# First batch's values: half of them loaded for all pairs at once, the other half added by GpSimd's accumulating transfers

## The chip, the cores and the metric

One core of a Trainium2 chip runs the whole program. The time is device microseconds of one execution. Engines are named TensorE (PE in the profile, PEld for its weight loads), VectorE (DVE), ScalarE (ACT), GpSimd (POOL) and SyncE (SP). SyncE, ScalarE and GpSimd also issue transfers (SPq, ACTq, POOLq).

## The reference

An attention block feeds two feed-forward blocks. Only the attention's pooled half matters for the change.

```python
factor = 4; Sd = S // factor            # S = 576, so 144 pooled positions
q_d = q.reshape(B, H, Sd, factor, D).mean(axis=3)    # k_d and v_d in the same way
out_up = np.repeat(sm_attn(q_d, k_d, v_d), factor, axis=2)
mask = np.abs(pos[:, None] - pos[None, :]) < factor
out_local = softmax(where(mask, q k^T / sqrt(D), -1e9)) @ v
x = out_up + out_local                  # B=4, H=8, D=64 -> 2304 tokens x 512
h = x @ w_in;  x = where(h > 0, h, exp(min(h, 0)) - 1) @ w_out      # 512 -> 2048 -> 512
out = (silu(x @ w_gate) * (x @ w_val)) @ w_out2                     # 512 -> 1536 -> 512
```

## The kernel before, in words

Everything is float32. A matrix product of the two feed-forward blocks is done as three products of a high part and a low part (`three_passes`, L570 to L574); ScalarE rounds to get the high part and VectorE subtracts to get the low one, for weights (L1104, L793) and for activations.

The attention is cut into 48 units: a unit `u` is one pair of heads (`pair_of`, 4 pairs) and 192 queries of a batch. Each unit goes through `pe_scores` (L489), a masked maximum on VectorE (L750), exponentials on ScalarE (L1053), `dve_normalise` (L762), `pe_transposes` (L516), a copy out of PSUM by ScalarE (`act_copies`, L1064), `pe_outputs` (L524) and `dve_output` (L774), whose sum is split into `x_hl` by L1074 and L787. `pe_outputs` first multiplies the probabilities with the windows of values (L536, 12 products), then adds the pooled part into other columns of the same bank.

Units 0 to 3 are the prologue: batch 0, first 192 queries, pairs 0 to 3. They run before the first feed-forward product (`pe_hidden`, L576) and their order is written out by hand on each engine (L691 to L712 for TensorE, L970 to L993 for VectorE, L1187 to L1210 for ScalarE, L1325 for GpSimd, L1453 for SyncE). Each engine works strictly in that order. TensorE also runs `pe_filler` (L484), products of zeros that nobody reads.

The pooled values of batch 0 come from `v_raw`, which holds all four tokens of each pooled row, for four pairs. SyncE loads it pair by pair (`load_vraw`, four transfers a pair: 48, 24, 24 and 48 partitions with 2,048 bytes in a row) between the windows (`load_vwin`). Pair 1 is summed by GpSimd first (`pool_pool_v`: six additions of halves, L1289, then three folds into `v_pool`, L1293) and used by `pe_outputs(1)` through L558, 12 products. Pairs 0, 2 and 3 (`SUMMED_BY_PRODUCT`) are summed by TensorE: `pe_outputs` multiplies each of the four tokens by itself (L546, 48 products), and GpSimd sums them afterwards for units 4 to 11 of the same batch, waiting for `outputs_done`.

GpSimd's order is: constants and zeroed rows, `pool_pool_k(2)`, `pool_pool_k(3)` (pooled keys of units 2 and 3, which wait for their queries and keys together on one semaphore), `pool_pool_v` four times, then for batches 1 to 3 `pool_add_rows`, which loads one token of each pooled row for all pairs (L1305) and adds the other three by accumulating transfers (L1307, four transfers a token: 48, 24, 24 and 48 partitions, 512 bytes in a row).

Keys and windows of the prologue are loaded by SyncE, its queries by ScalarE (`load_q`, two transfers a unit). Weight pieces (256 KB, `load_piece_a`, L1374) follow on SyncE; from piece number `ALIASED` = 20 on they land where `v_raw` and the other tiles of the prologue lie, and so wait for them.

## Time and profile before

| what | us |
|---|---|
| runs | 972.29, 973.19, 2401.41 |
| median of the runs | 973.19 |
| profiled execution, its own time | 974.45 |
| its span in the trace | 972.6 |
| TensorE busy in the span | 964.2 (99%) |
| first feed-forward product starts | 25.59 |

The span is what the trace covers; the execution's own time is 1.85 us longer. The third run stands apart from the other two and from the profiled execution, and is left out of every comparison. A line such as L546 is a line of the kernel before. In the chain of waits each piece is what the next one waited for. "x48" is a count of instructions merged into one row. In brackets stands the idle time of the engine before a row and what ended it.

### The profile page before, as it was taken

What the parts mean: (1) busy time and instruction counts of PE and PEld (TensorE: products, weight loads), DVE (VectorE), ACT (ScalarE), POOL (GpSimd) and SP (SyncE); (2) the same over time, 40 slices, a digit from 0 to 9 for tenths busy, and PEclk for the clock granted to TensorE, in tenths of its full rate; (3) what the DMA queues carried; (4) which work ended last, traced back from release to release, by engine and by line L of the source; (5) the groups of instructions that cost most, each with busy time, mean ns of one, the idle gap of its engine ahead of it and who ended that gap; (6) DMA issues with size and microseconds to landing.
All of it is one profiled execution on the core that took longest, in us unless ns stands there. A gap on an engine that the chain in (4) does not pass through costs nothing.

```text
span 972.6 us, 20170 instructions
## 1 busy us (share of the span) xinstructions
PE 964.2 (99%) x7916; PEld 912.4 (94%) x7917; DVE 604.1 (62%) x1364; ACT 385.2 (40%) x1027; POOL 163.0 (17%) x210
## 2 busy tenths in 40 slices
PE   8999999999999999999999999999999999999998
PEld 5989999999999999999999999999999999999998
DVE  7687656566555566555348884634749946667552
ACT  5576544335334434434325623232324521322221
POOL 7304420004000000000006930000008910000000
PEclk9799999999999999999999999999999999999999
DMA  9534531116111211110132301112023132120202
GB/s 248 181 122 97 115 56 55 27 49 129 27 29 36 75 45 37 60 28 17 36 128 81 104 14 43 54 45 66 1 87 114 64 107 88 44 87 23 88 10 78
DMA packets 55661, 67.88 MB, mean 70 GB/s; under 512 B 6760, under 2 KB 37832, under 8 KB 55568
## 3 DMA queue, kind: packets, MB, share of 16 engines
q1 hardware_dynamic: 48112, 62.67, 20.6%
q0 software_dynamic: 6816, 3.55, 2.7%
q8 instruction: 63, 1.03, 0.4%
q10 hardware_dynamic: 640, 0.39, 0.2%
q14 instruction: 30, 0.25, 0.1%
HBM read 52.42 MB, written 14.16 MB: 68 GB/s over the span
## 4 chain that ended last, share of the span: by engine, by line
PE 94%; ACT 3%; DVE 2%; DMA 1%; issue 0%; ACTq 0%; DVEq 0%
PE bank L572 29%; PE bank L573 28%; PE bank L574 28%; PE bank L536 2%; PE bank L500 2%; PE bank L521 2%; PE bank L558 1%; PE bank L512 1%; ACT weights L1104 1%; DMA q_sb<-qT 1%; PE bank L546 1%; ACT prob L1060 1%; PE bank L487 0%; DVE g_sb L818 0%; ACT g_sb L1093 0%
## 5 line engine op out<-in xcount | busy, mean ns | idle before, releaser
L574 PE MATMUL bank<-x_hl,gv_hl 128*128 128x256 f32 x768 | 217.8, 284 | 0.0
L573 PE MATMUL bank<-x_hl,gv_hl 128*128 128x256 f32 x768 | 217.8, 284 | 0.0
L572 PE MATMUL bank<-x_hl,gv_hl 128*128 128x256 f32 x768 | 217.7, 283 | 0.0
L572 PE MATMUL bank<-x_hl,weights 128*128 128x384 f32 (+1 forms) x448 | 149.1, 333 | 1.5 <-DVE weights L793 1.4
L573 PEld LDWEIGHTS bank<-x_hl,gv_hl 128*128 128x128 f32 x768 | 147.6, 192 | 0.9
L572 PEld LDWEIGHTS bank<-x_hl,gv_hl 128*128 128x128 f32 x768 | 147.6, 192 | 0.9
L572 PE MATMUL bank<-g_hl,weights 128*128 128x384 f32 (+1 forms) x448 | 147.8, 330 | 0.0
L574 PEld LDWEIGHTS bank<-x_hl,gv_hl 128*128 128x128 f32 x768 | 147.6, 192 | 0.0
L1314 POOL TENSOR_TENSOR gv_hl<-gv_raw,gv_hl 128x256 fp32r<-128x256 f32 x84 | 72.5, 898 | 447.9 <-ACT gv_hl L1110 447.9
L573 PE MATMUL bank<-x_hl,weights 128*128 128x384 f32 (+1 forms) x448 | 145.2, 324 | 0.0
L574 PE MATMUL bank<-x_hl,weights 128*128 128x384 f32 (+1 forms) x448 | 145.0, 324 | 0.0
L574 PE MATMUL bank<-g_hl,weights 128*128 128x384 f32 (+1 forms) x448 | 143.5, 320 | 0.0
L573 PE MATMUL bank<-g_hl,weights 128*128 128x384 f32 (+1 forms) x448 | 143.4, 320 | 0.0
L820 DVE TENSOR_SCALAR g_sb<-g_sb 128x384 f32<-128x384 f32 x80 | 30.4, 380 | 107.0 <-ACT g_sb L1095 107.0
L572 PEld LDWEIGHTS bank<-g_hl,weights 128*128 128x128 f32 x448 | 84.6, 189 | 8.6 <-issue 8.1
L572 PEld LDWEIGHTS bank<-x_hl,weights 128*128 128x128 f32 x448 | 86.4, 193 | 3.1 <-DVE weights L793 2.6
L572 PE MATMUL bank<-u_hl,w_hl 128*128 128x512 f32 (+1 forms) x240 | 88.7, 370 | 0.0
L573 PE MATMUL bank<-u_hl,w_hl 128*128 128x512 f32 (+1 forms) x240 | 88.7, 370 | 0.0
L574 PE MATMUL bank<-u_hl,w_hl 128*128 128x512 f32 (+1 forms) x240 | 88.4, 368 | 0.0
L573 PEld LDWEIGHTS bank<-x_hl,weights 128*128 128x128 f32 x448 | 86.6, 193 | 0.0
L574 PEld LDWEIGHTS bank<-x_hl,weights 128*128 128x128 f32 x448 | 86.4, 193 | 0.0
L573 PEld LDWEIGHTS bank<-g_hl,weights 128*128 128x128 f32 x448 | 84.8, 189 | 0.0
(127 smaller groups left out, 1605.7 us busy)
## 6 DMA issues: line engine op xcount, KB each, us to landing
landing<-w SPq DMA_DIRECT2D x32, 256.0 KB, 4.7
x_raw<-yT_scratch SPq DMA_DIRECT2D x14, 512.0 KB, 4.4
v_win<-v_windows SPq DMA_DIRECT2D x46, 105.0 KB
q_sb<-qT SPq DMA_DIRECT2D x88, 48.0 KB, 2.3
partT_scratch<-out_sb SPq DMA_DIRECT2D x16, 256.0 KB, 2.2
out_sb<-partT_scratch SPq DMA_DIRECT2D x4, 1024.0 KB, 5.1
outT<-out_sb SPq DMA_DIRECT2D x16, 256.0 KB, 2.0
k_sb<-kT SPq DMA_DIRECT2D x14, 288.0 KB, 3.5
```

The lines of the kernel that those rows point to most:

```text
L500: nc.tensor.matmul(x[rows, t * WIN:(t + 1) * WIN], q[:, half, t * QT:(t + 1) * QT], k[:, k0:k0 + WIN], start=True, stop=True)
L512: mm = nc.tensor.matmul(x[rows, LOC:SCORES], q_pool[:, u % 2, half, :], k_pool[:, p, :], start=True, stop=True)
L521: mm = nc.tensor.transpose(x[0:CHUNK, t * P:(t + 1) * P], prob(u)[:, t * CHUNK:(t + 1) * CHUNK], ident[:, :])
L536: nc.tensor.matmul(y[cols, t * QT:(t + 1) * QT], v[:, t, cols], pT[:, t * P + half * QT:t * P + (half + 1) * QT], start=True, stop=True)
L546: mm = nc.tensor.matmul(y[cols, GROUP:GROUP + PQ], v_raw[:, p, c, r, cols], pT[0:PK, at:at + PQ], start=(c == 0 and r == 0), stop=(c == TI ...
L558: mm = nc.tensor.matmul(y[cols, GROUP:GROUP + PQ], v_pool[:, a % 2, p, c, cols], pT[:, at:at + PQ], start=(c == 0), stop=(c == TILES - 1))
L572: nc.tensor.matmul(out, w_hi, x_hi, start=first, stop=False)
L573: nc.tensor.matmul(out, w_hi, x_lo, start=False, stop=False)
L574: return nc.tensor.matmul(out, w_lo, x_hi, start=False, stop=last)
L820: nc.vector.tensor_scalar(g, g, 1.0, -1.0, ALU.min, ALU.add).then_inc(t_done, 1)
L1060: op = nc.scalar.activation(e, e, ACT.Exp, bias=neg_max[:, r, t:t + 1], scale=SCALE, accum_out=row_sum[:, r, t:t + 1])
L1314: nc.gpsimd.tensor_tensor(gv_hl[2 * p + j][:, 1, w, :], gv_raw[2 * p + j][:, w, :], gv_hl[2 * p + j][:, 0, w, :].bitcast(F32), ALU.subtrac ...
```

## The change

`v_raw` (four tokens) becomes `v_half` (two tokens). SyncE loads tokens 0 and 1 of every pooled row for all four pairs at once, in four transfers (`load_halves`), before the windows and the pieces. GpSimd then waits for them and adds tokens 2 and 3 of all pairs by four accumulating transfers (`pool_add_halves`, after `pool_pool_k(3)`). Then it folds each pair's two rows with three additions (`pool_pool_v` without its six first additions), in the order 1, 2, 3, 0. Only unit 0 is still summed by products (24 in place of 48); units 2 and 3 now use `v_pool`, 12 products each. `pe_transposes(1)` goes ahead of `pe_outputs(0)`. The queries of unit 2 are issued by SyncE after the four keys. Pieces from number 20 on also wait for `outputs_done` of the prologue.

```diff
--- before.py
+++ after.py
@@ -178,8 +178,8 @@
 
 
 
-ORDER_V = [1, 0, 2, 3]
-SUMMED_BY_PRODUCT = (0, 2, 3)
+ORDER_V = [1, 2, 3, 0]
+SUMMED_BY_PRODUCT = (0,)
 
 
 
@@ -285,7 +285,7 @@
         q_first = first("q_first", [P, 2, 2, GROUP], F32)
         k_first = first("k_first", [P, 2, SEQ], F32)
         v_win_first = first("v_win_first", [CHUNK, 2, TILES, P], F32)
-        v_raw = first("v_raw", [PK, PAIRS, TILES, POOL, P], F32)
+        v_half = first("v_half", [PK, PAIRS, TILES, 2, P], F32)
         prob_first = first("prob_first", [P, PROLOGUE, PROBS], F32)
         probT_first = first("probT_first", [CHUNK, 2, LOCT], F32)
         band = first("band", [P, BANDW], F32)
@@ -348,8 +348,8 @@
         qk_first_loaded = [sem(f"qk_first_loaded{j}") for j in range(2)]
         vwin_loaded = [sem(f"vwin_loaded{j}") for j in range(2)]
         vwin_first_loaded = [sem(f"vwin_first_loaded{j}") for j in range(2)]
-        v_raw_loaded = [sem(f"v_raw_loaded{p}") for p in range(PAIRS)]
-        v_half_sums, v_pooled, v_rows_added = sem("v_half_sums"), sem("v_pooled"), sem("v_rows_added")
+        v_half_loaded, v_half_added = sem("v_half_loaded"), sem("v_half_added")
+        v_pooled, v_rows_added = sem("v_pooled"), sem("v_rows_added")
         piece_loaded = [sem(f"piece_loaded{j}") for j in range(LOADS)]
         w_hi_done, w_lo_done = sem("w_hi_done"), sem("w_lo_done")
 
@@ -537,14 +537,14 @@
                                      pT[:, t * P + half * QT:t * P + (half + 1) * QT], start=True, stop=True)
             if u in SUMMED_BY_PRODUCT:
 
-                pe.wait_ge(v_raw_loaded[p], 64)
+                pe.wait_ge(v_half_added, 64)
                 for c in range(TILES):
-                    for r in range(POOL):
+                    for r in range(2):
                         for half in range(2):
                             cols = slice(DH * half, DH * half + DH)
                             at = c * P + half * QT
-                            mm = nc.tensor.matmul(y[cols, GROUP:GROUP + PQ], v_raw[:, p, c, r, cols], pT[0:PK, at:at + PQ],
-                                                  start=(c == 0 and r == 0), stop=(c == TILES - 1 and r == POOL - 1))
+                            mm = nc.tensor.matmul(y[cols, GROUP:GROUP + PQ], v_half[:, p, c, r, cols], pT[0:PK, at:at + PQ],
+                                                  start=(c == 0 and r == 0), stop=(c == TILES - 1 and r == 1))
                 mm.then_inc(outputs_done, 1)
                 return
             if a == 0:
@@ -697,8 +697,8 @@
             pe_filler(pe, 5)
             pe_transposes(pe, 0)
             pe_filler(pe, 3)
+            pe_transposes(pe, 1)
             pe_outputs(pe, 0)
-            pe_transposes(pe, 1)
             pe_transposes(pe, 2)
             pe_outputs(pe, 1)
             pe_transposes(pe, 3)
@@ -1174,8 +1174,9 @@
 
         @block.scalar
         def _(act):
-            for u in range(PROLOGUE):
-                load_q(act, u)
+            load_q(act, 0)
+            load_q(act, 1)
+            load_q(act, 3)
             act.wait_ge(pool_step, 5)
             for half in range(2):
                 rows = slice(QT * half, QT * half + QT)
@@ -1276,19 +1277,20 @@
             nc.gpsimd.tensor_tensor(k_pool[:, pair_of(u), :], k_halves[:, :, 0], k_halves[:, :, 1],
                                     ALU.add).then_inc(k_late_pooled, 1)
 
+        def pool_add_halves(pool):
+
+            pool.wait_ge(v_half_loaded, 64)
+            for c in range(TILES):
+                for to, h, rows in pooled_rows(c):
+                    pool.dma_start(v_half[to, :, c, :, :], v_rows[0, :, rows, h, 2:POOL, :].rearrange("p k r d -> k p r d"),
+                                   accum_op=ALU.add).then_inc(v_half_added, 16)
+
         def pool_pool_v(pool, i):
-
             p = ORDER_V[i]
-            pool.wait_ge(v_raw_loaded[p], 64)
-            if p in SUMMED_BY_PRODUCT:
-                pool.wait_ge(outputs_done, p + 1)
-            x = v_raw[:, p, :, :, :]
-            for c in range(TILES):
-                for h in range(2):
-                    cols = slice(DH * h, DH * h + DH)
-                    nc.gpsimd.tensor_tensor(x[:, c, 0:2, cols], x[:, c, 0:2, cols], x[:, c, 2:4, cols], ALU.add).then_inc(v_half_sums, 1)
-            pool.wait_ge(zero_rows_set, 3)
-            pool.wait_ge(v_half_sums, 2 * TILES * (i + 1))
+            if i == 0:
+                pool.wait_ge(v_half_added, 64)
+                pool.wait_ge(zero_rows_set, 3)
+            x = v_half[:, p, :, :, :]
             for c in range(TILES):
                 add = nc.gpsimd.tensor_tensor(v_pool[0:PK, 0, p, c, :], x[:, c, 0, :], x[:, c, 1, :], ALU.add)
             add.then_inc(v_pooled, 1)
@@ -1339,6 +1341,7 @@
             nc.gpsimd.memset(v_pool[:, :, :, :, :], 0.0).then_inc(zero_rows_set, 1)
             for u in range(2, PROLOGUE):
                 pool_pool_k(pool, u)
+            pool_add_halves(pool)
             for i in range(PAIRS):
                 pool_pool_v(pool, i)
             for a in range(1, BATCH):
@@ -1366,10 +1369,11 @@
             sp.wait_ge(zero_rows_set, 2)
             sp.dma_start(vwin_home(u)[PK:CHUNK, :, :], v_windows[a, row, p, :, at:at + TILES, :]).then_inc(done, 16)
 
-        def load_vraw(sp, p):
+        def load_halves(sp):
             for c in range(TILES):
                 for to, h, rows in pooled_rows(c):
-                    sp.dma_start(v_raw[to, p, c, :, :], v_rows[0, p, rows, h, :, :]).then_inc(v_raw_loaded[p], 16)
+                    sp.dma_start(v_half[to, :, c, :, :],
+                                 v_rows[0, :, rows, h, 0:2, :].rearrange("p k r d -> k p r d")).then_inc(v_half_loaded, 16)
 
         def load_piece_a(sp, i):
             n = ORDER_A[i]
@@ -1377,6 +1381,7 @@
             if n >= ALIASED:
                 sp.wait_ge(k_late_pooled, 2)
                 sp.wait_ge(v_pooled, PAIRS)
+                sp.wait_ge(outputs_done, PROLOGUE)
             sp.dma_start(raw(n), w1[n // 2] if n % 2 == 0 else w2[n // 2]).then_inc(piece_loaded[i % LOADS], 16)
 
         def wait_room(sp, h, p, at, size):
@@ -1454,15 +1459,13 @@
         def _(sp):
             for u in range(PROLOGUE):
                 load_k(sp, u)
+            load_q(sp, 2)
+            load_halves(sp)
             load_vwin(sp, 0)
-            load_vraw(sp, 0)
             load_vwin(sp, 1)
-            load_vraw(sp, 1)
             load_vwin(sp, 2)
-            load_vraw(sp, 2)
             load_piece_a(sp, 0)
             load_vwin(sp, 3)
-            load_vraw(sp, 3)
             load_piece_a(sp, 1)
             load_piece_a(sp, 2)
             load_piece_a(sp, 3)
```

## Rows read from the trace of the kernel before

**Rows 1.** Page, parts 1 and 2: TensorE's busy time, its granted clock by slice

```profile
PE 964.2 (99%) x7916; PEld 912.4 (94%) x7917; DVE 604.1 (62%) x1364; ACT 385.2 (40%) x1027; POOL 163.0 (17%) x210
...
PEclk9799999999999999999999999999999999999999
```

**Rows 2.** Chain that ended last, 0 to 45 us: start, us, what

```profile
2.62 5.79 DMA q_sb<-qT
...
8.45 0.59 PE bank L500 x12
...
16.32 0.57 PE bank L536 x12
16.89 1.53 PE bank L546 x48
...
20.13 0.34 PE bank L558 x12
...
21.44 1.72 PE bank L546 x48
...
23.65 2.01 PE bank L546 x48
25.66 0.46 PE bank L572
...
31.02 0.90 PE bank L500 x12
...
34.94 0.12 PE bank L574
```

**Rows 3.** Stretches 12 to 85 us: busy per engine, PEclk, DMA share, GB/s

```profile
12.00:16.00 4.00, 3.93 (x35) 1.84 (x29) 3.86 (x14) 3.40 (x19) 3.19 (x8) 1.00 1.02 229
16.30:20.40 4.10, 3.74 (x91) 3.35 (x91) 3.89 (x14) 2.99 (x12) 3.19 (x7) 1.00 1.01 268
20.40:24.50 4.10, 4.10 (x109) 3.68 (x107) 3.50 (x9) 2.26 (x6) 3.96 (x9) 1.00 1.00 345
24.50:34.70 10.20, 10.20 (x75) 9.55 (x72) 6.58 (x14) 4.66 (x12) 8.48 (x17) 0.50 0.53 152
...
34.70:85.00 50.30, 48.21 (x528) 45.42 (x528) 39.20 (x114) 36.44 (x121) 3.67 (x6) 1.00 0.42 132
```

**Rows 4.** Timeline, GpSimd, 11 to 24 us: start, us, engine, line, tile

```profile
11.28 0.87 POOL L1274 TENSOR_TENSOR k_halves<-k_first 128x144 f32<-128x144 f32 x2 [0.34 <-DMA q_first<-qT]
...
12.23 0.42 POOL L1276 TENSOR_TENSOR k_pool<-k_halves 128x144 f32<-128x144 f32 x1
...
13.38 2.73 POOL L1289 TENSOR_TENSOR v_raw<-v_raw 48x128 f32<-48x128 f32 x6 [0.73 <-DMA v_raw<-v_rows]
...
16.25 1.41 POOL L1293 TENSOR_TENSOR v_pool<-v_raw 48x128 f32<-48x128 f32 x3
...
21.57 2.12 POOL L1293 TENSOR_TENSOR v_pool<-v_raw 48x128 f32<-48x128 f32 x3
```

**Rows 5.** Timeline, transfers issued by ScalarE and SyncE, 3 to 9 us

```profile
3.26 2.56 ACTq L474 DMA_DIRECT2D q_first<-qT  x4
...
6.99 1.59 SPq L1372 DMA_DIRECT2D v_raw<-v_rows  x4
```

**Rows 6.** Timeline, GpSimd's accumulating transfers of later batches

```profile
83.93 3.98 POOL L1307 DMA_DIRECT2D v_pool<-v_rows  x4 [2.87 <-DMA v_pool<-v_rows]
92.34 3.84 POOL L1307 DMA_DIRECT2D v_pool<-v_rows  x4 [4.44 <-DMA v_pool<-v_rows]
...
235.57 3.83 POOL L1307 DMA_DIRECT2D v_pool<-v_rows  x4 [2.30 <-DMA v_pool<-v_rows]
```

**Rows 7.** Timeline, VectorE, 16.8 to 20.2 us

```profile
16.86 0.51 DVE L772 TENSOR_SCALAR prob_first<-prob_first,row_inv 128x144 f32<-128x144 f32 x1
...
18.71 0.36 DVE L781 TENSOR_TENSOR x_raw<-bank,o_pool 128x192 f32<-128x192 f32 x1
...
19.68 0.51 DVE L772 TENSOR_SCALAR prob_first<-prob_first,row_inv 128x144 f32<-128x144 f32 x1
```

## The prediction, made before the change was run

> **What bounds the kernel now.** I read the page first. TensorE is busy 964.2 of 972.6 us [rows 1], so what counts is when TensorE reaches its long run of feed-forward products and whether it is ever without work behind that. The clock line shows one dip, in the second of the 40 slices [rows 1]. Next I read the chain of waits over the first 45 us, since the whole change lies there. It hangs on a query transfer until 8.41 us, then runs almost without a break through TensorE's scores, fillers, transposes and outputs until the first feed-forward product at 25.66 us [rows 2]. Three blocks of 48 products with `v_raw` stand in it: 1.53, 1.72 and 2.01 us [rows 2]. Then the stretches: from 24.5 to 34.7 us TensorE has 0.50 of its clock (1.2 in place of 2.4 GHz), and from 34.7 to 85 us it is busy 48.21 of 50.3 us, so some 2.1 us at most are idle there [rows 3]. The transfer engines are full (share 1.00 to 1.02) from 12 to 24.5 us [rows 3]. Last, GpSimd's timeline, which carries the new work [rows 4, 6].
>
> So a microsecond won or lost before 25.66 us moves the end by about a microsecond, and what happens off TensorE counts only as far as TensorE waits for it. Everything that changes lies in some 35 us of 973. The largest plausible effect is a few microseconds.
>
> **The change part by part.**
>
> *Products removed.* Unit 0 keeps 24 of 48 products: half of 1.53 us, 0.77 us less [rows 2]. Units 2 and 3 lose 48 each (1.72 + 2.01 us) and get the 12 products with `v_pool` that unit 1 has (0.34 us each) [rows 2]: 3.73 - 0.68 = 3.05 us less. Together TensorE has 3.8 us less to do. That is the most the change can win here, if nobody has to be waited for.
>
> *Loads.* The queries of unit 3 were waited for by GpSimd until 11.28 us [rows 4]. They were the last two of four transfers that ScalarE issued from 3.26 to 5.82 us [rows 5]. Now they are issued half that block earlier, 1.3 us, and those of unit 2 go through SyncE, past which the values, windows and pieces are moved back by two issues (half of the four of ScalarE: 1.3 us). TensorE does not wait for either before, so on its path this is worth 0 (bounds -0.5 to +0.5 us: the transfer that ended at 8.41 us keeps its place on ScalarE's queue, but what it competes with changes a little). GpSimd can be done with the keys between 12.65 us (12.23 + 0.42) and 1.3 us less, 11.35 [rows 4].
>
> *When the first halves are there.* The second pair of `v_raw`, issued by 8.58 us [rows 5], landed at about 13.38 us [rows 4]. Before that SyncE had issued four keys, two pairs and two windows: 1,152 + 576 + 210 = 1,940 KB. The halves are complete behind four keys, 48 KB of one unit's queries (96 KB in the two transfers as issued) and 576 KB, some 1,820 KB. 120 KB less at the stretch's 229 GB/s [rows 3] is 0.5 us, so 12.8 us. I take 12.7 for GpSimd's start (bounds 11.4, the keys, and 13.4, as before).
>
> *The accumulating transfers.* The trace has them for later batches: four issues take 3.84 to 3.98 us, and the last lands 2.30 to 4.44 us after that [rows 6]. So a batch costs 6.1 to 8.4 us. Here each has the same partitions and rows, but twice the bytes. I take the upper end, 8.4, because the transfer engines are full here, while their share was 0.42 in the stretch to 85 us, in which the later batches begin [rows 3]. The sums are then in place at 12.7 + 8.4 = 21.1 us. Low end 11.4 + 6.1 = 17.5. High end 13.4 + 8.4 and the extra 288 KB at half the stretch's 268 GB/s [rows 3], 2.1 us: 23.9.
>
> One rule speaks to this place. The Trainium skill, DMA: Bandwidth & Descriptors, section "Queues, rings and completion order", says that each transfer engine takes turns between the queues that have work. By it the sums need not stand behind the pieces that SyncE has queued already, and the 8.4 us would hold; if they did stand behind four pieces (1 MB), the high end would be passed. No row of before shows accumulating transfers beside a full queue.
>
> *The wait that is added.* `pe_transposes(1)` now stands first and needs the normalised unit 1, which was ready at 17.37 us [rows 7]. Where it began its window products before, at 16.32 us [rows 2], it now waits 1.0 us for that. With 0.5 us of transposes (my estimate: 3 products beside 12 that take 0.57) and 0.57 of window products [rows 2], it is at the wait for the sums at about 18.4 us. It then stands until 21.1: 2.7 us. Behind it on TensorE stand `pe_transposes(2)` and everything else. VectorE's `dve_output(0)` waits for unit 0, and with it, in VectorE's order, the normalisation of unit 3; ScalarE's copy of unit 2 and `x_hl` wait too. GpSimd folds beside it.
>
> *After the sums (T = 21.1 us).* TensorE's own work: 0.77 (rest of unit 0), two transposes of 0.5, three outputs of 0.57 + 0.34 [rows 2]: 4.5 us, so not before T + 4.5. VectorE: unit 0's output ended 0.65 us after TensorE's [rows 2, 7] and the normalisation of unit 3 was ready 1.12 us later (19.07 to 20.19) [rows 7]: T + 2.6, transposed by T + 3.1, copied half a microsecond later. GpSimd: three folds a pair take 1.41 to 2.12 us [rows 4]; the third pair is ready at T + 4.2 to T + 6.4. I take 1.8 us a pair, near the middle: T + 5.4. Unit 3's 12 products (0.34) follow: T + 5.8 = 26.9 us. GpSimd is the latest of the three. Before, it was 25.66. **So the first feed-forward product is 1.2 us later**: 3.8 us of work is gone; 1.0 us of waiting for unit 1, 2.7 for the transfers and 1.3 (5.8 - 4.5) for the folds have come in its place.
>
> *What VectorE has left then.* It has fallen behind by the same wait: outputs 1 to 3, their low parts and three weight pieces stand in its order (nine instruction groups of 0.36 to 1.12 us by rows 7, some 6 us from T + 2.6 on). The low part of unit 3 comes at about T + 8.9. TensorE wants it after 15 products of the first two steps. At the low clock, 24 products took 31.02 - 25.66 = 5.36 us, 0.22 us each [rows 2], so it gets there at T + 9.1: no stall. At full clock (0.12 us each [rows 2]) it would get there at T + 7.6 and stand for 1.3 us.
>
> *The clock.* Before, TensorE was never idle for long from 16.3 to 24.5 us (7.84 of 8.2 us busy, with small products) and still lost half its clock for the 10.2 us behind it [rows 3]. Now less of that work is there and 3.7 us of idle time before 21.1. I take it that the low stretch is still there and covers the same 9 us of feed-forward products: nothing changes. From each microsecond of low clock under full work hangs half a microsecond. The Trainium skill, TensorE: Matmul & The Clock Gate, section "What's actually happening", says that low is the state of rest and that activity releases it. By it an idle stretch would bring the low clock sooner or keep it longer, which is the third rival below. That the clock fell while TensorE was nearly always busy shows that its busy share does not tell it.
>
> *Off the path.* GpSimd loses 24 first additions (2.73 us a pair [rows 4]), but it was busy only 3.67 of the 50.3 us behind them [rows 3]. Pieces from number 20 on wait for `v_pool` of all pairs, which is there at about T + 7.2 = 28 us; before, GpSimd summed until near the end of the stretch to 34.7 us (8.48 of 10.2 busy [rows 3]), so no price. The three folds of pair 0, which TensorE doesn't wait for in the prologue, cost nothing either.
>
> **Sum.** -3.8 + 1.0 + 2.7 + 1.3 = +1.2 us against the profiled execution's own 974.45 us (972.6 of span and 1.85 around it): 975.65. The median of the runs is 973.19, 1.26 below that execution, so I forecast 973.19 + 1.2 = 974.4 us.
>
> **The rivals.**
>
> *Slower: issuing is slowed by VectorE.* The mechanism is GpSimd's issue of the four transfers between 12.7 and 17 us, while VectorE is busy 3.86 of 4 us [rows 3]. The same folds took 1.41 us once and 2.12 another time [rows 4], a factor of 1.5, so GpSimd does lose time beside VectorE. With that factor 3.9 us of issue become 5.9, T is 23.1, and the first product is 3.2 us late: 976.4 us. It decides from any stretching over 1.1 on, since TensorE waits already. Against it: in later batches the four issues took between 3.83 and 3.98 us [rows 6]. The Trainium skill, SBUF — State Buffer, section "Who interferes with whom", says that VectorE in some forms of copy and `tensor_scalar` locks GpSimd out, which would hit the writing of transfer descriptors; it speaks for this rival, and the rows of later batches, with VectorE at work too, against.
>
> *Faster: the sums come early.* With T at or below 18.4 us (bounds 17.5 to 23.9) TensorE doesn't wait for transfers. The folds then still set T + 5.8 = 24.2: 1.5 us less, 971.7 us. For it: the batch's low end of 6.1 us. Against: the full transfer engines.
>
> *The clock is low for longer.* If idleness brings it sooner or keeps it 4 us longer under full work: +2.0 on top of 1.2, 976.4 us.
>
> *The clock is low for less of the products, or the dip falls earlier.* If the same 10.2 us began at 20.4 us, they would end at 30.6. Under full work some 40 products would run at 0.12 in place of 0.22 us, 4 us less, of which 1.3 us are lost in the wait for VectorE: 974.4 - 2.7 = 971.7 us.
>
> *The change does nothing of note:* the wait and the removed products cancel exactly; that is inside the forecast.
>
> **How the numbers follow.** Forecast 0.42. Slow issue 0.2. Longer low clock 0.12. Shorter or earlier low clock 0.16. Early sums 0.1. The range takes in all of these: from the two faster ones (971.7) less the 1.0 us by which the runs shown differ, 970.7, to the sums at their high end of 23.9 and a longer low clock together (2.8 + 1.2 + 2.0 = 6.0 over 973.19, 979.2), which I cut to 978.7. About what a measurement can tell from no change is 2%, 19.5 us, five times the largest term here. Only something the trace doesn't show at all (a first accumulating transfer that takes many microseconds to start, a second dip of the clock) would reach that: faster 0.01, same 0.96, slower 0.03.
>
> **What would show it.** In the profile after: `v_half`'s four accumulating issues on GpSimd begin at 12 to 13.4 us and take 3.9 us (5.9 by the slow-issue rival); GpSimd's first fold begins near 21 us; TensorE's idle time ahead of the 24 products with `v_half` is near 2.7 us; L558's three blocks of 12 stand behind folds; the first feed-forward product starts near 26.9 us; the stretch with clock 0.50 is some 10 us long and ends at 34 to 36 us. From 45 us on both traces should differ by a constant. I am wrong if the first product starts at 24 or at 29 us, or if the low stretch is much longer, shorter or absent, or if TensorE's idle time from 35 to 85 us grows by more than a microsecond.

## The result and the profile after

The changed kernel takes 980.85 us (median of 5 runs, 978.63 to 981.13); before takes 972.29 us beside it (median of 5, one of which took 2401.41 us and is left out of the ratio). The ratio is 1.0087, 95% interval 1.0071 to 1.0103. It is 8.6 us slower, within 2%. The forecast was 974.4 us and the range ended at 978.7, so the measured time lies outside it.

From the page of the profiled execution (979.9 us): its first line and parts 1 and 2.

```profile
span 978.1 us, 19952 instructions
...
PE 960.6 (98%) x7820; PEld 907.8 (93%) x7821; DVE 601.8 (62%) x1364; ACT 385.0 (39%) x1027; POOL 154.1 (16%) x190
...
PEclk9899999999999999999999999999999999999999
```

TensorE is busy 960.6 us in place of 964.2 [rows 1], and the span is 5.5 us longer. The 3.6 us are near the 3.8 of removed products only by chance: busy time also grows when the clock is low. The kernel with the queries alone (below), which has every product of before, was profiled at full clock and is busy 960.6 us too. The chain of waits over the first 50 us (start, us, what):

```profile
5.72 6.62 DMA v_half<-v_rows
...
12.65 1.43 POOL v_half L1285 x2
...
14.62 11.88 DMA v_half<-v_rows
...
26.55 1.52 PE bank L546 x24
28.06 0.82 PE bank L521 x3
...
29.72 0.61 PE bank L558 x12
...
36.74 0.33 PE bank L572
```

Where before had TensorE's work almost without a break from 8.45 to 25.66 us [rows 2], one transfer now holds the chain for 11.88 us: the third of the four sums. TensorE's timeline, with the 24 products of unit 0 and the first feed-forward product, and then GpSimd's show the same:

```profile
16.18 0.57 PE L536 MATMUL bank<-probT_first,v_win 118*64 118x64 f32 x12
26.55 1.52 PE L546 MATMUL bank<-probT_first,v_half 48*64 48x48 f32 x24 [9.80 <-DMA v_half<-v_rows]
...
33.77 0.36 PE L572 MATMUL bank<-x_hl,weights 128*128 128x192 f32 x1
```

```profile
12.65 4.05 POOL L1285 DMA_DIRECT2D v_half<-v_rows  x4 [0.85 <-DMA v_half<-v_rows]
26.57 3.46 POOL L1295 TENSOR_TENSOR v_pool<-v_half 48x128 f32<-48x128 f32 x8 [9.87 <-DMA v_half<-v_rows]
```

The four sums are issued in 4.05 us from 12.65 us, nearly as forecast (3.9 from 12.7). The last one lands 9.8 us after that, at 26.5 us. The later batches needed 2.30 to 4.44 us [rows 6]. The same stretches as in [rows 3] (columns: busy us and count of TensorE, its weight loads, VectorE, ScalarE, GpSimd, then the granted clock, the share of the transfer engines, GB/s):

```profile
16.30:20.40 4.10, 0.45 (x12) 0.31 (x12) 0.21 (x1) 1.00 (x4) 0.41 (x1) 0.95 1.15 265
20.40:24.50 4.10, 0.00 (x0) 0.00 (x0) 0.00 (x0) 0.00 (x0) 0.00 (x0) 0.50 1.09 250
24.50:34.70 10.20, 8.14 (x108) 7.05 (x108) 5.82 (x16) 3.38 (x8) 5.68 (x12) 0.55 0.43 139
34.70:85.00 50.30, 47.84 (x529) 44.69 (x530) 39.00 (x109) 37.03 (x119) 1.03 (x2) 1.00 0.43 126
```

From 16.8 to 26.5 us TensorE stands, from 20.4 to 24.5 us no engine has any work, and the transfer engines are full (share 1.09 to 1.15). TensorE's clock is at half from 20 to 33.6 us, hence over the second part of the wait and the outputs, and full when the first feed-forward product starts at 33.77 us. Behind 34.7 us the two traces are alike.

### The profile page after: what moved, and what is told of

Same layout as the page of the kernel before. It is cut to its first block, busy times and chain, and to the rows that moved or that the text cites. A ratio compares the mean times of both kernels' runs of the same rounds, so it can differ in the third digit from the quotient of the medians.

```text
span 978.1 us, 19952 instructions
## 1 busy us (share of the span) xinstructions
PE 960.6 (98%) x7820; PEld 907.8 (93%) x7821; DVE 601.8 (62%) x1364; ACT 385.0 (39%) x1027; POOL 154.1 (16%) x190
## 4 chain that ended last, share of the span: by engine, by line
PE 91%; ACT 3%; DVE 2%; DMA 2%; issue 1%; SPq 0%; POOL 0%; DVEq 0%; ACTq 0%
PE bank L572 28%; PE bank L573 28%; PE bank L574 28%; PE bank L536 2%; DMA v_half<-v_rows 2%; PE bank L521 2%; PE bank L500 1%; PE bank L558 1%; ACT weights L1104 1%; PE bank L512 1%; ACT prob L1060 1%; DVE weights L793 1%; ACT g_sb L1093 0%; DVE g_sb L818 0%; ACT g_sb L1091 0%
## 5 line engine op out<-in xcount | busy, mean ns | idle before, releaser
L572 PE MATMUL bank<-x_hl,weights 128*128 128x384 f32 (+1 forms) x448 | 147.3, 329 | 2.5 <-DVE weights L793 1.7
L573 PE MATMUL bank<-x_hl,weights 128*128 128x384 f32 (+1 forms) x448 | 143.4, 320 | 0.0
L574 PE MATMUL bank<-x_hl,weights 128*128 128x384 f32 (+1 forms) x448 | 143.2, 320 | 0.0
L572 PEld LDWEIGHTS bank<-x_hl,weights 128*128 128x128 f32 x448 | 84.6, 189 | 4.2 <-DVE weights L793 2.9
L573 PEld LDWEIGHTS bank<-x_hl,weights 128*128 128x128 f32 x448 | 84.8, 189 | 0.0
L574 PEld LDWEIGHTS bank<-x_hl,weights 128*128 128x128 f32 x448 | 84.7, 189 | 0.0
```

What stands on the lines that cost most here:

```text
L572: nc.tensor.matmul(out, w_hi, x_hi, start=first, stop=False)
L573: nc.tensor.matmul(out, w_hi, x_lo, start=False, stop=False)
L574: return nc.tensor.matmul(out, w_lo, x_hi, start=False, stop=last)
```

## Experiments

Ratios are to the kernel before, run on the same chip beside each. In the short diffs, lines that stay are left out. One thing has to be known to read the times: the kernel before doesn't always have the same clock. Of its 35 executions beside the kernels with the order, the queries or half the products alone, 20 had a mean granted clock of 1.000 (median 970.71 us) and 15 less (973.38 us). The profiled execution of before, 974.45 us, is one of the latter.

### Which traffic the sums wait for

**Pieces held.** SyncE waits for the sums before it issues pieces 1 and on.

```diff
             load_vwin(sp, 3)
+            sp.wait_ge(v_half_added, 64)
             load_piece_a(sp, 1)
```

> SyncE holds pieces 1 on and the next queries and keys back until the sums are in. Theory Q (the sums share full transfer engines with what SyncE has queued behind the values: ten pieces, 2.6 MB, and two units' queries and keys by 16.3 us): the last sum lands 2.3 to 4.5 us after the last issue in place of 9.8, so near 20 us, the first feed-forward product starts near 27 us in place of 33.8, and the time falls by 4 to 7 us, to 974 to 977. Theory R (an accumulating transfer of this size is slow by itself): still 8 us or more after the last issue, and the time stays or grows, since the pieces now come late too.

Measured: 973.91 us (7 runs), ratio 1.0026 (1.0005 to 1.0047). GpSimd's timeline, then the parts of the two queues in the transfers from 13 us until the sums were in, first of this kernel (13 to 21 us), then of the changed one (13 to 27 us). q0 is GpSimd's queue, q1 SyncE's; columns are packets, MB and share of the 16 engines' time.

```profile
13.21 4.01 POOL L1285 DMA_DIRECT2D v_half<-v_rows  x4
20.55 5.68 POOL L1295 TENSOR_TENSOR v_pool<-v_half 48x128 f32<-48x128 f32 x12 [3.32 <-DMA v_half<-v_rows]
```

```profile
q0 software_dynamic: 704, 0.59, 53.5%
q1 hardware_dynamic: 139, 0.19, 9.1%
```

```profile
q1 hardware_dynamic: 2003, 2.88, 71.7%
q0 software_dynamic: 704, 0.59, 26.7%
```

The same 704 packets and 0.59 MB of sums land 3.3 us after the last issue (17.22 to 20.5) when 0.19 MB go beside them, and 9.8 us after it when 2.88 MB do. Theory Q holds: the landing, the first feed-forward product (27.01 us) and the time came as it said. The time is 6.9 us below that of the changed kernel, 5.9 us by the two ratios.

**Plain writes, half the bytes, and some pieces let through.** The first takes `accum_op` away, so that tokens 2 and 3 overwrite tokens 0 and 1; the second adds token 2 alone and leaves out token 3; the third puts the wait of the held kernel three pieces later.

```diff
-  v_rows[0, :, rows, h, 2:POOL, :]..., accum_op=ALU.add)
+  v_rows[0, :, rows, h, 2:POOL, :]...)
```
```diff
-  pool.dma_start(v_half[to, :, c, :, :], v_rows[0, :, rows, h, 2:POOL, :]...
+  pool.dma_start(v_half[to, :, c, 0, :], v_rows[0, :, rows, h, 2, :]...
```
```diff
             load_piece_a(sp, 3)
+            sp.wait_ge(v_half_added, 64)
             load_qk(sp, 4)
```

> GpSimd's four transfers write tokens 2 and 3 over tokens 0 and 1 and do not add them (so two of the four tokens are left out of the pooled values). Theory Q: nothing to do with adding, the last one still lands 8 to 10 us after the last issue. Theory R: it lands 3 to 5 us after it, and issuing takes less (2.4 to 2.6 us in place of 4.05).

> Only token 2 is added, in 512-byte rows as in the later batches (token 3 is left out). If the bytes or a row's length set the landing: half, 5 us after the last issue, first feed-forward product 4 to 5 us earlier. Theory Q with the two queues taking turns in packets: the number of rows is the same, so the landing stays within 2 us of 9.8.

> SyncE lets pieces 1 to 3 (786 KB) through and holds back only what follows, the next queries and keys and pieces 4 to 9. Theory Q: the landing goes with what is queued beside the sums, so it comes between the two, 5 to 8 us after the last issue (3.3 with all held, 9.8 with none). If only the later part matters: 3.3 again.

Measured (the three kernels of this group ran once each):

| kernel | last issue to landing | time |
|---|---|---|
| changed kernel | 9.8 us | 979.9 (profiled) |
| plain writes | 8.4 us | 977.48 |
| half the bytes | 7.4 us | 978.29 |
| pieces 1 to 3 let through | 4.7 us | 974.58 |
| pieces held | 3.3 us | 973.91 (median) |

GpSimd's timeline with plain writes:

```profile
13.22 2.60 POOL L1285 DMA_DIRECT2D v_half<-v_rows  x4
24.19 5.68 POOL L1294 TENSOR_TENSOR v_pool<-v_half 48x128 f32<-48x128 f32 x12 [8.37 <-DMA v_half<-v_rows]
```

Adding makes issuing longer (4.05 in place of 2.60 us) and costs little at the landing: 8.4 of 9.8 us are there without it. So theory R, which fell with the held pieces already, gets no support here either. Half the bytes gave 2.4 us back, half of what a landing set by bytes alone would have given; it lies just outside the 2 us that I had put on theory Q. With pieces 1 to 3 (786 KB) let through it is 4.7 us, just under the 5 to 8 us expected; so in this one trace most of the delay comes from what is queued later, pieces 4 to 9 and two units' queries and keys.

### What the wait does to the clock

**Filled wait.** 40 filler products between unit 0's window products and the wait.

```diff
+                pe_filler(pe, 40)
                 pe.wait_ge(v_half_added, 64)
```

> 40 filler products (8.6 us) stand on TensorE in the wait for the sums. The wait still ends near 26.5 us. If idleness brought the low clock at 20 us, it now stays at full through the wait, unit 0's 24 products take 0.8 us in place of 1.5, and the seven microseconds from there to the first feed-forward product shrink to about 6. If the clock falls later instead, over the feed-forward products, the time grows by 2 to 4 us. With no link between idleness and clock the low stretch stays at 20 to 33.5 us.

Measured: 980.68 us (4 runs), 1.0101 (1.0086 to 1.0116), so the same as the changed kernel. Its stretches (columns as above):

```profile
20.00:21.00 1.00, 1.00 (x7) 0.44 (x5) 0.00 (x0) 0.00 (x0) 0.00 (x0) 1.00 1.17 280
28.00:33.00 5.00, 2.93 (x57) 2.57 (x57) 4.40 (x11) 2.54 (x6) 3.91 (x7) 1.00 0.69 227
34.00:35.00 1.00, 1.00 (x7) 0.80 (x5) 0.57 (x3) 0.76 (x2) 0.00 (x0) 0.60 0.00 0
36.00:44.00 8.00, 8.00 (x48) 7.45 (x48) 5.24 (x15) 5.00 (x16) 0.00 (x0) 0.50 0.47 139
```

TensorE's timeline:

```profile
30.58 0.36 PE L573 MATMUL bank<-x_hl,weights 128*128 128x192 f32 x1
...
33.14 0.33 PE L573 MATMUL bank<-x_hl,weights 128*128 128x192 f32 x1 [1.66 <-DVE x_hl L788]
```

With TensorE at work the clock is still full at 20 to 33 us, where the idle kernel has half of it. Each of unit 0's 24 products takes 218 ns in place of 303, and the first feed-forward product starts 3.2 us earlier (30.58 for 33.77). But then TensorE stands 1.66 us for a low part of VectorE, and the low stretch comes later, from 34.2 to 44.4 us, and lies on the feed-forward products. What was won at the outputs is lost at these two places. The time did not grow by the 2 to 4 us expected for this case.

**Held and filled.** The held kernel with 12 fillers in the same place.

```diff
+                pe_filler(pe, 12)
                 pe.wait_ge(v_half_added, 64)
```

> Held pieces, and 12 filler products (2.6 us) in what is left of the wait. If the idle wait is what brings the low clock at 19.6 us, the clock stays at full there, and the time falls by 1 to 2 us against the held kernel (973.9) if it does not fall later, or rises by 1 to 3 if the low stretch moves on to the feed-forward products, as it did with 40 fillers.

Measured: 974.46 us (6 runs), 1.0035 (1.0023 to 1.0047): no gain, and no loss of 1 to 3 us either, though the low stretch of the trace (27.7 to 34.5 us) lies on the feed-forward products. Two of the six executions had a mean clock of 1.000 and took 974.45 and 974.67 us, as long as the others. So here the clock was not what held it. This was the first sign that something else stands close behind TensorE. Its trace, with a clock of 0.996, has TensorE waiting 1.6 us for VectorE's low part of the activations.

### What the folds cost

**Held, no folds awaited.**

```diff
-SUMMED_BY_PRODUCT = (0,)
+SUMMED_BY_PRODUCT = (0, 2, 3)
```

> The kernel with held pieces, and units 2 and 3 take their pooled values by 24 products each from the summed halves, as unit 0 does, so TensorE waits for one pair's fold and not for three. Theory F (GpSimd's folds set the pace behind the sums): the 7 us between the start of unit 0's 24 products and the first feed-forward product shrink by 1 us or more in spite of 24 more products (0.03 to 0.06 us each), and the time falls by 0.5 to 1.5 us. Rival (TensorE's own work at the low clock and VectorE's normalisation set it): they grow by 0.5 to 1 us.

Measured: 977.11 us (4 runs), 1.0054 (1.0037 to 1.0071), 3.2 us slower than held with folds. From the start of unit 0's 24 products to the first feed-forward product it is 9.1 us (20.96 to 30.10), held with folds 6.5 us (20.52 to 27.01). That is 2.6 us more, where the rival had 0.5 to 1. Each block of 24 products of units 2 and 3 took 1.52 us at the low clock, and the low stretch was twice as long (13.7 us, held with folds 6.8), so the 3.2 us are not all theirs: the one execution of the four with a mean clock of 0.996 took 973.77 us, as long as held with folds; the three near 977.1 had 0.993. Theory F falls: taking two of three folds away gained nothing, and in neither kernel does the trace show TensorE waiting for one.

### What the removed products are worth

**Pair 0 whole.** Held pieces. Unit 0 takes all four tokens of pair 0 by 48 products and doesn't wait; only pairs 1 to 3 are loaded as halves and summed by transfers. Not shown in the short diff: `pe_outputs(0)` stands ahead of `pe_transposes(1)` again, as before, and a `load_vraw` loads pair 0 behind the first windows.

```diff
-ORDER_V = [1, 2, 3, 0]
-SUMMED_BY_PRODUCT = (0,)
+ORDER_V = [2, 3, 1, 0]
+SUMMED_BY_PRODUCT = (0, 1)
-                pe.wait_ge(v_half_added, 64)
+                if u == 0:
+                    pe.wait_ge(v_raw_loaded, 64)
+                else:
+                    pe.wait_ge(v_half_added, 64)
+                n, x = (POOL, v_raw[:, :, :, :]) if u == 0 else (2, v_half[:, p - 1, :, :, :])
```

> Held pieces; pair 0 is loaded whole (288 KB) and unit 0 takes 48 products as before, without waiting for the sums; only pairs 1 to 3 are loaded as halves and summed by transfers; unit 1 takes 24 products, units 2 and 3 wait for folds of their own pairs, which come first. Unit 0, its output on VectorE and the normalisation of unit 3 then stand ahead of the wait. The sums land near 20 us, the first feed-forward product starts near 24 us (25.7 in the profile of before). If the start there sets the end, the time is 969 to 971, a little below before; if the low clock falls on the feed-forward products, 972 to 974.

Measured: 975.48 us (4 runs), 1.0046 (1.0029 to 1.0063). The start of the feed-forward products was met, but not the time: neither the 969 to 971 us nor the 972 to 974 us for a low clock. TensorE's timeline, and its longest wait from 23 us on:

```profile
23.53 0.36 PE L578 MATMUL bank<-x_hl,weights 128*128 128x192 f32 x1
...
26.54 0.33 PE L578 MATMUL bank<-x_hl,weights 128*128 128x192 f32 x1 [2.10 <-DVE x_hl L793]
...
29.07 0.50 PE L578 MATMUL bank<-x_hl,weights 128*128 128x192 f32 x1 [0.97 <-DVE x_hl L793]
```

```profile
PE bank L578 <- DVE x_hl L793: 3.1, 2, 2.1
```

The first product starts at 23.53 us, 2.1 us before that of the profiled kernel before. Then TensorE stands 2.10 and 0.97 us for the low parts of units 2 and 3 (L793 there is L787 before). VectorE hadn't become faster. The low clock of this trace begins later, at 28.1 us.

**Parts of the change alone, and half the products.** Three edits of the kernel before: unit 1's transposes ahead of unit 0's outputs; unit 2's queries issued by SyncE; units 0, 2 and 3 multiply two of four tokens.

```diff
-            pe_outputs(pe, 0)
             pe_transposes(pe, 1)
+            pe_outputs(pe, 0)
             pe_transposes(pe, 2)
```
```diff
-            for u in range(PROLOGUE):
-                load_q(act, u)
+            load_q(act, 0)
+            load_q(act, 1)
+            load_q(act, 3)
...
                 load_k(sp, u)
+            load_q(sp, 2)
             load_vwin(sp, 0)
```
```diff
-                    for r in range(POOL):
+                    for r in range(2):
```

> The kernel before with the transposes of unit 1 ahead of unit 0's outputs, and nothing else of the change. The prediction priced this at 1.0 us of waiting for unit 1's normalisation on TensorE. If TensorE's order sets the end: 0.5 to 1.5 us slower than before. If VectorE's and ScalarE's work behind it sets the end: within 0.5 us.

> The kernel before with unit 2's queries issued by SyncE after the keys, and nothing else. GpSimd's pooled keys come 1 us earlier, as in the changed kernel, windows and values are issued 1.4 us later. Priced at 0: within 0.5 us of before.

> The kernel before in which units 0, 2 and 3 multiply only two of the four tokens (24 products each in place of 48, so half of the pooled values is left out for them), with no wait added. This is what removing products is worth when nobody is waited for. By the prediction's sum (TensorE's own work is the path): 72 products less at 0.032 to 0.042 us, 2.3 to 2.7 us faster. By the theory formed on the kernel with pair 0 whole (VectorE's low parts of units 2 and 3 come next, and TensorE waits for them): under 1 us faster, or slower if the thinner work brings the low clock.

| kernel | median, runs | ratio (interval) |
|---|---|---|
| order alone | 973.67, 12 | 1.0032 (1.0013 to 1.0052) |
| queries alone | 971.49, 12 | 0.9999 (0.9987 to 1.0012) |
| half the products | 971.59, 11 | 0.9999 (0.9987 to 1.0010) |

The order alone costs 2.5 us: at a clock of 1.000 its six executions have a median of 972.06, 1.3 us above before's 970.71; of the six others one took 974.04 and five 977.3 to 979.6, 3.9 us or more above before's 973.38. The queries alone cost nothing, as forecast. And removing 72 products without any wait is worth nothing in the median. By clock: at 1.000 it is 970.76 us (4 executions) against 970.71 (20), below it 971.72 (7) against 973.38 (15). So at full clock nothing was gained; under a low clock there may be a gain, which seven executions with clocks from 0.993 to 0.998 don't show for sure. VectorE's timeline, rows of its output of unit 1 (L781) and its low part of unit 3 (L787), first with the queries alone (all products; profiled without a low stretch), then with half the products, then in the changed kernel:

```profile
19.99 0.36 DVE L781 TENSOR_TENSOR x_raw<-bank,o_pool 128x192 f32<-128x192 f32 x1
...
25.81 0.36 DVE L787 TENSOR_TENSOR x_hl<-x_raw,x_hl 128x192 fp32r<-128x192 f32 x1 [0.43 <-ACT x_hl L1074]
```

```profile
20.41 0.36 DVE L781 TENSOR_TENSOR x_raw<-bank,o_pool 128x192 f32<-128x192 f32 x1
...
26.29 0.50 DVE L787 TENSOR_TENSOR x_hl<-x_raw,x_hl 128x192 fp32r<-128x192 f32 x1 [0.43 <-ACT x_hl L1074]
```

```profile
30.82 0.36 DVE L781 TENSOR_TENSOR x_raw<-bank,o_pool 128x192 f32<-128x192 f32 x1
...
36.23 0.36 DVE L787 TENSOR_TENSOR x_hl<-x_raw,x_hl 128x192 fp32r<-128x192 f32 x1 [0.43 <-ACT x_hl L1074]
```

From the one to the end of the other it is 6.2, 6.4 and 5.8 us, whatever TensorE has to do. TensorE with the queries alone, then with half the products:

```profile
24.06 0.36 PE L572 MATMUL bank<-x_hl,weights 128*128 128x192 f32 x1
...
26.05 0.27 PE L574 MATMUL bank<-x_hl,weights 128*128 128x192 f32 x1
26.32 0.33 PE L572 MATMUL bank<-x_hl,weights 128*128 128x192 f32 x1
```

```profile
23.00 0.36 PE L572 MATMUL bank<-x_hl,weights 128*128 128x192 f32 x1
...
24.53 0.33 PE L572 MATMUL bank<-x_hl,weights 128*128 128x192 f32 x1 [0.62 <-DVE x_hl L787]
...
26.93 0.33 PE L572 MATMUL bank<-x_hl,weights 128*128 128x192 f32 x1 [0.84 <-DVE x_hl L787]
```

With all products, TensorE is level with VectorE: its 18th feed-forward product starts at 26.05 us and takes 0.11 us of its time, to 26.16 us, and the low part of unit 3, which the 19th needs, is ready at 26.17. With half of them it starts 1.1 us earlier (23.00 for 24.06, though unit 1's scores start 0.25 us later in that trace) and then waits 0.62 and 0.84 us for L787, which is more than it had won.

**Taking VectorE's pieces out of the way.** The same new order of VectorE in three kernels: half the products; pair 0 whole (once with four fillers ahead of the third chunk of the first step, once without); and before itself.

```diff
             dve_x_low(dve, 1)
-            dve_weight_low(dve, 1)
             dve_output(dve, 2)
+            dve_weight_low(dve, 1)
             dve_x_low(dve, 2)
-            dve_weight_low(dve, 2)
             dve_output(dve, 3)
             dve_x_low(dve, 3)
+            dve_weight_low(dve, 2)
```

> The kernel before with half the products of units 0, 2 and 3 (half of their pooled values left out), and VectorE's second weight piece behind unit 2's output and its third behind unit 3's low part. Theory V (VectorE's train from unit 1's output to unit 3's low part, some 6 us in a fixed order, is the second bound that hides the removed products): with the two pieces out of its way the low part of unit 3 comes 1 to 1.5 us earlier, and the time is now 0.5 to 1.5 us below before, where it was the same without the new order. Rival (the removed products were hidden by something else, or cost nothing): still the same as before.

> The kernel with pair 0 whole, VectorE's second weight piece behind unit 2's output and its third behind unit 3's low part, and four filler products ahead of the third chunk of the first feed-forward step. If VectorE's order is the bound there (it had TensorE wait 3.1 us), the low part of unit 3 comes 1 to 1.5 us earlier and the time falls by that from 975.5, and to 971 or less in executions without a low clock. If the low clock still falls on the feed-forward products: 973 to 975.

> The kernel with pair 0 whole and VectorE's new order, without the four filler products. If it was the order of VectorE that brought it from 975.5 to 971.7: stays at 971 to 972. If it was the fillers, by holding the clock: back to 973 to 975, and more executions with a low clock.

> The kernel before with VectorE's new order alone, all products and all values. TensorE's products then set the end: the same as before, within 0.7 us. If VectorE was the later of the two in before already: 0.5 to 1 us faster, and this is the version that beats both.

| kernel | median, runs | ratio (interval) |
|---|---|---|
| half the products, new order | 970.16, 12 | 0.9976 (0.9963 to 0.9989) |
| pair 0 whole, new order, fillers | 971.74, 11 | 0.9997 (0.9984 to 1.0010) |
| pair 0 whole, new order | 972.97, 12 | 1.0005 (0.9992 to 1.0018) |
| before, new order | 971.73, 12 | 0.9989 (0.9975 to 1.0002) |

With half the products the new order turns nothing into 0.24%, 2.3 us. Part of that is the clock: 11 of its 12 executions had 1.000, of before 14 of 29. Among those at 1.000 it is 970.11 against 970.87, 0.8 us, which is in theory V's range. With all products the new order alone shows no sure gain. So either of the two engines hides what is taken from the other. With pair 0 whole the order brings 975.5 back to the time of before, with fillers or without; what the four fillers add (0.9997 and 1.0005) can't be told apart from nothing. The mean clock was under 1.000 in 9 of 12 executions without fillers and in 4 of 11 with them, but before had it in 15 of 29 beside the one and in 15 of 35 beside the other.

**A version that computes everything.** Before with the new order, and GpSimd sums pair 3 right behind pair 1.

```diff
-ORDER_V = [1, 0, 2, 3]
-SUMMED_BY_PRODUCT = (0, 2, 3)
+ORDER_V = [1, 3, 0, 2]
+SUMMED_BY_PRODUCT = (0, 2)
```

> The kernel before, all values in it, no accumulating transfers: GpSimd sums pair 3 right behind pair 1, so that unit 3 takes 12 products with the sums in place of 48, and VectorE's new order is in. Theory V gives what is left of the gain where nobody waits: TensorE has about 1.2 us less to do before the first feed-forward product. If the sums of pair 3 are there by 23 us (pair 1's took 4.3 us and ended at 17.7): 0.5 to 1 us faster than before. If GpSimd's additions come later than that beside VectorE: the same or up to 1 us slower.

Measured: 972.04 us (12 runs), 1.0016 (1.0000 to 1.0032), so no gain where 0.5 to 1 us was expected. At a clock of 1.000 it is even 1.5 us slower (971.98, 9 executions, against 970.49, 9). Pair 3 was there in time (folded by 22.4 us, used at 23.62), and the first feed-forward product came at 24.38. TensorE's timeline has a gap inside unit 2's products that I can't explain from the trace:

```profile
20.49 0.55 PE L546 MATMUL bank<-probT_first,v_raw 48*64 48x48 f32 x11
21.61 1.39 PE L546 MATMUL bank<-probT_first,v_raw 48*64 48x48 f32 x37 [0.58 <-issue]
...
23.62 0.83 PE L558 MATMUL bank<-probT_first,v_pool 118*64 118x48 f32 x12
```

No version that computes everything beat the kernel before.

## Why the prediction was wrong

**The landing of the sums.** This is the step that failed first: "a batch costs 6.1 to 8.4 us", so T = 21.1. T was 26.5, above the high end of 23.9 too. The start (12.65 for 12.7) and the issuing (4.05 for 3.9) were right. The landing was taken from batches that ran beside an engine share of 0.42 [rows 3]; for full engines 2.1 us were added, and at the high end alone. The held kernel shows that the price was right for quiet queues (7.3 us from first issue to landing), and the changed one that beside a full queue it is 13.9 us. I had counted the queue up to the values, but not what SyncE issues behind them: 3.49 MB went through the engines from 13 to 27 us, at 249 GB/s, and only 0.59 of them were sums. The change itself lets SyncE run ahead, since the values take four transfers (1.88 us) in place of sixteen: pieces 4 to 9 are issued from 13.2 us on, in before from 18.3. I read the rule of the Trainium skill on the queues (DMA: Bandwidth & Descriptors, "Queues, rings and completion order") as good news: taking turns, the sums need not stand behind the pieces. The traces agree that both queues move together, 704 packets with 0.59 MB and 2,003 with 2.88 MB over the same stretch. But beside a queue that stayed full the landing took three times as long as beside a nearly empty one (9.8 and 3.3 us); from the rule followed a share, not the old price.

In the sum this is the wait that was added: "2.7 for the transfers" was 9.80 us. 5.4 us of the difference are the late sums. The other 1.7 come from TensorE, which was at the wait at 16.75 us and not at 18.4, since unit 1 was normalised at 15.6 us in place of 17.37 [rows 7]; being early saved nothing.

**After the sums.** "Unit 3's 12 products (0.34) follow: T + 5.8" became 7.2 us (26.55 to 33.77). TensorE's own terms were priced at full clock: 0.77 for unit 0's 24 products, which took 1.52 at half clock. "GpSimd is the latest of the three" was wrong as well: its folds took 5.68 us for all twelve, at the fast end of 1.41 to 2.12 a pair, and TensorE waited for none.

**The clock.** "The low stretch is still there and covers the same 9 us of feed-forward products" failed. It began at 20 us, in the wait, and ended at 33.6, so the feed-forward products ran at full clock. In the profiled execution this gave back 2.7 us: unit 4's scores, behind the first 24 products, were reached 3.8 us behind the first product in place of 5.4, and the next step ran at full clock as well. So 1.2 forecast + 6.9 (33.77 in place of 26.9) - 2.7 is the 5.4 us between the two profiled executions (974.45 and 979.9). The fourth rival (the dip falls earlier) had this mechanism, but with sums in time. The Trainium skill (TensorE: Matmul & The Clock Gate, "What's actually happening") has low as the state of rest, and the traces agree: the clock fell at 20.0 us, when TensorE had stood since 16.8, and the filled wait kept it up. But in the kernel before it fell under nearly full busy time (7.84 of 8.2 us [rows 3]), so both occur.

**The reference.** Of the 3.1 us between these 5.4 and the 8.6 of the medians, 2.2 come from taking the profiled execution of before for the usual one (974.45 against 972.29), and 0.9 from the changed kernel's, which lay below its median (979.9 against 980.85). The one of before had a low stretch that more than half of its executions don't have (59 of 100 beside the experiments had a mean clock of 1.000); in the changed kernel all five have it. Against the trace with the queries alone, which is before at full clock (span 968.3), the changed kernel is 9.8 us longer, and all of that is there at the first feed-forward product (33.77 against 24.06): unit 0's pooled products start 10.6 us later (26.55 for 15.95; 9.8 of it is the wait), and the way from there takes 7.2 in place of 8.1 us. In both traces TensorE starts unit 1's scores at 7.6 us; in the profiled kernel before it started them at 8.45 [rows 2], since a query transfer landed later there. Such starts differ by up to 1.7 us between the traces (7.6 to 9.3), so single starts within 2 us of each other say little by themselves.

**The removed products.** "-3.8" was the largest gain in the sum, and it is the term whose reasoning failed. "So a microsecond won or lost before 25.66 us moves the end by about a microsecond" holds here for what is lost, not for what is won: half the products alone gave 0.9999. At full clock the term was worth nothing there; with the late landing it could not show in the changed kernel at all. I had VectorE's train in the working ("the low part of unit 3 comes at about T + 8.9"; it came at T + 10.0), but weighed it only against the late sums, not as a bound that at full clock already stood level with TensorE (26.17 and 26.16 us with the queries alone). It also counted 15 products ahead of that low part, where the order of steps has 18. In the profiled kernel before, with its low clock, there was room:

```profile
26.84 0.36 DVE L787 TENSOR_TENSOR x_hl<-x_raw,x_hl 128x192 fp32r<-128x192 f32 x1 [0.43 <-ACT x_hl L1074]
```

The low part was ready at 27.20 us and TensorE came to it at 29.54. At full clock from 25.66 us on it would have come at 27.6 (18 products of 0.11, an estimate), 0.4 us behind the low part: much less room than 3.8 us.

**Rivals.** Slow issue by VectorE: no, 4.05 us, beside a VectorE busy 3.62 of them. Early sums: no. The longer low clock: 13.6 us in place of 10.2, but over the wait and the outputs. A full queue was named only in the high end and in a sentence behind it, not as a rival with a price, and it was the one that decided.

**What was right.** The times of GpSimd's issue, the price of nothing for the queries, the wait of about 1 us for unit 1 (0.6 in the trace; with all its followers the order costs 1.3 us at full clock), and that a constant difference remains behind 45 us (unit scores that start at 51.33 us in before start at 56.85, 5.5 us later, and 5.5 us it is at the end).

## What to carry to other kernels

Price a transfer that is waited for by everything queued on the same engines until it lands, the transfers issued after it by other engines included; if the waiting engine can't go on, let the less urgent queue wait for it first. A chain of waits names one engine, but a second one may stand level behind it: before counting removed work as gain, find when the next engine's result is ready and when it is wanted. And take the granted clock of several executions before adding to one of them.

## What was not expected of the hardware

The kernel before has a stretch at half clock in 15 of 35 executions (41 of 100 over all experiments) and a mean clock of 1.000 in the others, with the same instructions; by the medians it costs 2.7 us (973.38 against 970.71). With unit 1's transposes first the low stretch came in 6 of 12 and lasted 23.9 us in the profiled execution, which is one of them; by the medians it costs 5.7 us (977.8 against 972.06). An accumulating issue of GpSimd costs 1.01 us on average against 0.65 for a plain one (4.05 and 2.60 for four).
